# Scaling the attention probabilities by gate over row sum before their transposes, instead of scaling the product with the values after it

## What was changed

Each probability tile is multiplied in place by its row's gate over row sum before it is transposed: the long tile by ScalarE (`long_scale`), the short one by VectorE (`unit_scale`, which also makes the scale of the unit in three small operations). The transposes wait for these scalings. The widened scales, their transposes and evacuations and the multiplication behind the product are gone; the high and low parts are taken from the product's PSUM tile directly. The probabilities have three buffers instead of two. On VectorE the scaling of unit u+1 stands ahead of the row maxima of unit u+2. The gates are made before the first unit's scaling, the sixth value projection is issued ahead of the scores, and the first two projections of the fill ahead of the first transposes.

```diff
@@ -178,11 +177,10 @@
 
         ve = [w_reg(f"ve{b}", [P, CHUNKS, E * EH]) for b in range(B - 1)] + [main("ve_last", [P, CHUNKS, E * EH])]
         UC = CHUNKS + 1
-        pr = [main(f"pr{r}", [P, UC * P]) for r in range(2)]
+        PR = 3
+        pr = [main(f"pr{r}", [P, UC * P]) for r in range(PR)]
         RT = 3
         prT = [main(f"prT{r}", [P, UC, P]) for r in range(RT)]
-        zb = [main(f"zb{r}", [P, 2, P]) for r in range(2)]
-        yf = [main(f"yf{r}", [P, 2, P]) for r in range(2)]
         y_last = [[main(f"y_{nm}{r}", [P, 2, P], F32R) for nm in ("hi", "lo")] for r in range(2)]
         X2_AT = sizes[0] - 2 * 4 * NT * D
         assert main.pos <= main.base + X2_AT, main.pos - main.base - X2_AT
...
@@ -334,18 +332,18 @@
 
             return pair_rows(w) if units[2 * w][1] == EPAIRS - 1 else ()
 
-        AHEAD = [v0[5], fill[0].pop(0)]
-        order += [("att", 0), ("att", 1)] + AHEAD
+        AHEAD, fill[0] = fill[0], []
+        order += [("att", 0), ("att", 1)] + AHEAD + [("att", 2)]
         for u_ in range(NU + 3):
             if u_ < NU:
                 order += [("prT", u_, 0), ("prT", u_, 1)]
-                if u_ + 2 < NU:
+                if 0 < u_ < NU - 2:
                     order.append(("att", u_ + 2))
                 order += fill[u_]
             if u_ % 2 == 0 and u_ >= 4:
                 order += [("x2", n) for n in x2_after(u_ // 2 - 2)]
             if u_ % 2 == 0 and 2 <= u_ <= NU:
-                order += [("zb", u_ // 2 - 1), ("pv", u_ // 2 - 1)]
+                order.append(("pv", u_ // 2 - 1))
             order += mix.get(u_, [])
         X2_LAST = x2_after(NW - 1)[-1]
         order += h1_order[TM:]
...
@@ -885,11 +885,11 @@
                 key = ("att", u_)
                 ps = wait_filled(act, key)
                 act.wait_ge(max_ok, u_ + 1)
-                if u_ >= 2:
-                    after_pe(act, ("prT", u_ - 2, 1))
+                if u_ >= PR:
+                    after_pe(act, ("prT", u_ - PR, 1))
                 for k_, i, c0 in unit_tiles(u_):
                     cols = slice(c0, c0 + (i + 1) * P)
-                    last = nc.scalar.activation(pr[u_ % 2][:, cols], ps[:, cols], ACT.Exp,
+                    last = nc.scalar.activation(pr[u_ % PR][:, cols], ps[:, cols], ACT.Exp,
                                                 bias=negmax[:, u_, k_:k_ + 1], accum_out=rowsum[:, u_, k_:k_ + 1])
                 last.then_inc(free(key), 1)
 
...
@@ -901,18 +901,12 @@
                 nc.scalar.activation(prT[u_ % RT][:, 4:UC, :], ps[:, 0:(UC - 4) * P].rearrange("p (a t) -> p a t", t=P),
                                      ACT.Copy).then_inc(free(key), 1)
 
-            def zb_evac(w):
-                ps = wait_filled(act, ("zb", w))
-                if w >= 2:
-                    after_read(act, ("pv", w - 2))
-                nc.scalar.activation(zb[w % 2][:, :, :], ps[:, 0:2 * P].rearrange("p (a t) -> p a t", t=P), ACT.Copy)\
-                    .then_inc(free(("zb", w)), 1)
-
             def y_hi(w):
-                after_read(act, ("pv", w))
+                ps = wait_filled(act, ("pv", w))
                 if x2_after(w) and x2_after(w - 2):
                     after_pe(act, ("x2", x2_after(w - 2)[-1]))
-                nc.scalar.activation(y_parts(w)[0], yf[w % 2][:, :, :], ACT.Copy).then_inc(y_hi_ok, 1)
+                nc.scalar.activation(y_parts(w)[0], ps[:, 0:2 * P].rearrange("p (a t) -> p a t", t=P), ACT.Copy)\
+                    .then_inc(y_hi_ok, 1)
 
             def x2_hi(n):
                 ps = wait_filled(act, ("x2", n))
...
@@ -925,18 +919,30 @@
                 nc.scalar.activation(h1[0][:, b, m, :], ps[:, 0:D], ACT.Relu).then_inc(h1_hi_ok, 1)
 
             after_read(act, ("xT", NT - 1))
+            def long_scale(u_):
+
+                k_, i, c0 = unit_tiles(u_)[0]
+                cols = slice(c0, c0 + (i + 1) * P)
+                act.wait_ge(pscale_ok, u_ + 1)
+                nc.scalar.activation(pr[u_ % PR][:, cols], pr[u_ % PR][:, cols], ACT.Copy,
+                                     scale=pscale[:, u_, k_:k_ + 1]).then_inc(long_ok, 1)
+
+            gate_exp(0)
             softmax_exp(0)
-            v_evac(v0[5])
+            long_scale(0)
             for u_ in range(NU + 3):
                 if u_ + 1 < NU:
                     softmax_exp(u_ + 1)
                 if u_ % 2 == 1 and 3 <= u_ < NU - 1:
                     y_hi((u_ - 3) // 2)
                 if u_ == 0:
-                    gate_exp(0)
+                    for key in AHEAD:
+                        qk_hi(key)
                 if u_ < NU:
                     prT_evac(u_)
-                    for key in (AHEAD[1:] if u_ == 0 else []) + fill[u_]:
+                    if u_ + 1 < NU:
+                        long_scale(u_ + 1)
+                    for key in fill[u_]:
                         (qk_hi if key[0] == "qkproj" else v_evac)(key)
                     if u_ in GATES_AT[1:]:
                         gate_exp(GATES_AT.index(u_))
...
@@ -1261,40 +1265,27 @@
                 nc.vector.tensor_copy(prT[u_ % RT][:, 0:4, :],
                                       ps[:, 0:4 * P].rearrange("p (a t) -> p a t", t=P)).then_inc(free(key), 1)
 
-            def prob_scale(w):
-
-                after_read(dve, ("att", 2 * w))
-                after_read(dve, ("att", 2 * w + 1))
-                p = units[2 * w][1]
-                nc.vector.tensor_scalar(pscale[:, w, :, :], rowsum[:, 2 * w:2 * w + 2, :], 1e-9, None, ALU.add)\
-                    .then_inc(pstep, 1)
-                dve.wait_ge(pstep, 2 * w + 1)
-                nc.vector.reciprocal(pscale[:, w, :, :], pscale[:, w, :, :]).then_inc(pstep, 1)
-                dve.wait_ge(pstep, 2 * w + 2)
-                if w >= 2:
-                    after_pe(dve, ("zb", w - 2))
-                for k_ in range(2):
-                    n = pair_rows(w)[k_]
-                    last = nc.vector.tensor_tensor(pwide[w % 2][:, k_, :, :],
-                                                   pscale[:, w, :, k_:k_ + 1].to_broadcast([P, 2, EH]),
-                                                   gate[:, n, 2 * p:2 * p + 2].unsqueeze(2).to_broadcast([P, 2, EH]),
-                                                   ALU.mult)
-                last.then_inc(pscale_ok, 1)
-
-            def y_scale(w):
-
+            def unit_scale(u_):
+
+                after_read(dve, ("att", u_))
+                _, p, _, e = units[u_]
+                nc.vector.tensor_scalar(pscale[:, u_, :], rowsum[:, u_, :], 1e-9, None, ALU.add).then_inc(pstep, 1)
+                dve.wait_ge(pstep, 2 * u_ + 1)
+                nc.vector.reciprocal(pscale[:, u_, :], pscale[:, u_, :]).then_inc(pstep, 1)
+                dve.wait_ge(pstep, 2 * u_ + 2)
+                nc.vector.tensor_tensor(pscale[:, u_, :], pscale[:, u_, :], gate[:, tile_slice(u_ // 2), 2 * p + e],
+                                        ALU.mult).then_inc(pscale_ok, 1)
+                k_, i, c0 = unit_tiles(u_)[1]
+                cols = slice(c0, c0 + (i + 1) * P)
+                dve.wait_ge(pscale_ok, u_ + 1)
+                nc.vector.tensor_scalar(pr[u_ % PR][:, cols], pr[u_ % PR][:, cols], pscale[:, u_, k_:k_ + 1], None,
+                                        ALU.mult).then_inc(short_ok, 1)
+
+            def y_lo(w):
                 ps = wait_filled(dve, ("pv", w))
-                after_read(dve, ("zb", w))
-                if w >= 2:
-                    dve.wait_ge(y_lo_ok, w - 1)
-                nc.vector.tensor_tensor(yf[w % 2][:, :, :], ps[:, 0:2 * P].rearrange("p (a t) -> p a t", t=P),
-                                        zb[w % 2][:, :, :], ALU.mult).then_inc(free(("pv", w)), 1)
-
-            def y_lo(w):
-                after_read(dve, ("pv", w))
                 dve.wait_ge(y_hi_ok, w + 1)
                 hi, lo = y_parts(w)
-                rest(lo, yf[w % 2][:, :, :], hi, y_lo_ok)
+                rest(lo, ps[:, 0:2 * P].rearrange("p (a t) -> p a t", t=P), hi, free(("pv", w)))
 
             x2_count = [0]
 
...
@@ -1317,21 +1308,24 @@
                 ps = wait_filled(dve, key)
                 nc.vector.tensor_tensor(u[:, n, :], ps[:, 0:D], as_f32(x2[0][:, n, :]), ALU.add).then_inc(free(key), 1)
 
+            gates_rank(0)
             softmax_max(0)
             softmax_max(1)
-            gates_rank(0)
+            gates_norm(0)
+            unit_scale(0)
+            softmax_max(2)
             for u_ in range(NU + 3):
-                if u_ - 1 in GATES_AT:
+                if u_ - 1 in GATES_AT[1:]:
                     gates_norm(GATES_AT.index(u_ - 1))
-                if u_ % 2 == 1 and u_ < NU:
-                    prob_scale(u_ // 2)
                 if u_ < NU:
                     prT_evac(u_)
                 if u_ % 2 == 1 and 3 <= u_ < NU - 1:
                     y_lo((u_ - 3) // 2)
-                if u_ + 2 < NU:
+                if u_ + 1 < NU:
+                    unit_scale(u_ + 1)
```

(34 more changed lines are left out.)

## What the kernel has to compute

```python
logits = x @ w_gate
topk = np.argpartition(-logits, K, axis=-1)[..., :K]        # K = 2
sel = np.take_along_axis(logits, topk, axis=-1)
w = np.exp(sel - sel.max(-1, keepdims=True))
w /= w.sum(-1, keepdims=True) + 1e-09
for e in range(E):                                          # E = 4
    q, k, v = x @ wq[e], x @ wk[e], x @ wv[e]
    scores = np.where(causal, -1e9, scale * (q @ k.transpose(0, 2, 1)))
    a = np.exp(scores - scores.max(-1, keepdims=True))
    a /= a.sum(-1, keepdims=True) + 1e-09
    ye = a @ v @ wo[e]
    for kk in range(K):
        out += (topk[:, :, kk] == e)[..., None] * w[:, :, kk:kk + 1] * ye
```

## Where the time went without the edit

| what | us |
|---|---|
| time, median of 3 runs | 352.32 |
| lowest run | 352.13 |
| the profiled execution's own time | 352.09 |
| its span | 350.3 |
| TensorE matmuls busy | 341.5 (97%) |
| VectorE busy | 195.4 (56%) |
| ScalarE busy | 166.9 (48%) |
| exponentials (48 on ScalarE) | 30.1 |
| row maxima (48 on VectorE) | 27.6 |

### One profiled run, no edit

How to read it: one execution, slowest core, us unless ns; L and a number is a source line. 1 busy time by engine, 2 the same in 40 slices (tenths; PEclk the granted TensorE clock), 3 DMA queues, 4 the chain that set the end, 5 groups by cost and what they waited for, 6 DMA issues and landing times.

```text
span 350.3 us, 7515 instructions
## 1 busy us (share of the span) xinstructions
PE 341.5 (97%) x2900; PEld 301.8 (86%) x2900; DVE 195.4 (56%) x450; ACT 166.9 (48%) x380; POOL 62.3 (18%) x81
## 2 busy tenths in 40 slices
PE   7999999999899999999999999999999999999996
PEld 3788888899789889888889998898989999898986
DVE  7689998867995886877964446221213112141213
ACT  8566768556687776666674366321212121111210
POOL 2265444121012222000014435110000000000000
PEclk9999999999999999999999999999999999999999
DMA  6968536100221420140003414100002000020002
GB/s 168 280 209 256 184 94 161 50 0 2 45 92 46 98 87 0 30 107 4 2 2 82 132 43 117 35 2 0 0 2 75 2 0 0 2 75 0 2 0 75
DMA packets 12322, 22.38 MB, mean 64 GB/s; under 512 B 1408, under 2 KB 8672, under 8 KB 12288
## 3 DMA queue, kind: packets, MB, share of 16 engines
q1 hardware_dynamic: 12288, 21.92, 21.7%
HBM read 17.59 MB, written 1.97 MB: 56 GB/s over the span
## 4 chain that ended last, share of the span: by engine, by line
PE 88%; DVE 4%; ACT 3%; DMA 2%; issue 2%; SPq 1%; POOL 0%; DVEq 0%; POOLq 0%; ACTq 0%
PE psS L1695 18%; PE psB L1402 17%; PE psBcell L1402 15%; PE psS L1402 8%; PE psBcell L1455 4%; PE psS L1429 3%; PE psBcell L1614 3%; PE psBcell L1597 3%; PE psB L1614 2%; PE psB L1597 2%; PE psBcell L1447 2%; PE psS L1491 1%; PE psS L1498 1%; PE psS L1493 1%; DMA vone<-in_v 1%
## 5 line engine op out<-in xcount | busy, mean ns | idle before, releaser
L1695 PE MATMUL psS<-w_ch_hi,rT_lo 128*128 128x320 f32 x144 | 44.5, 309 | 0.0
L1695 PE MATMUL psS<-w_ch_lo,rT_hi 128*128 128x320 f32 x144 | 44.4, 309 | 0.0
L1695 PE MATMUL psS<-w_ch_hi,rT_hi 128*128 128x320 f32 x144 | 44.3, 308 | 0.0
L1389 DVE SCALAR_TENSOR_TENSOR rT_lo<-psB,rT_hi 128x512 fp32r<-128x512 f32 x18 | 12.4, 692 | 51.3 <-ACT rT_hi L993 51.3
L1389 DVE SCALAR_TENSOR_TENSOR rT_lo<-psBcell,rT_hi 128x512 fp32r<-128x512 f32 x18 | 12.4, 692 | 45.4 <-ACT rT_hi L993 45.4
L993 ACT ACTIVATE rT_hi<-psB 128x512 fp32r<-128x512 f32 x18 | 10.8, 600 | 52.0 <-PE psB L1402 52.0
L892 ACT ACTIVATE pr<-psS,negmax 128x768 f32<-128x768 f32 (+5 forms) x48 | 30.1, 638 | 10.0 <-issue 5.3
L993 ACT ACTIVATE rT_hi<-psBcell 128x512 fp32r<-128x512 f32 x18 | 10.8, 600 | 49.7 <-PE psBcell L1402 49.7
L643 POOL TENSOR_TENSOR w_ch_lo<-raw,w_ch_hi 128x640 fp32r<-128x640 f32 (+1 forms) x10 | 16.8, 1679 | 72.6 <-ACT w_ch_hi L736 72.5
L1402 PE MATMUL psS<-ks,qs 128*128 128x512 f32 (+3 forms) x128 | 29.3, 353 | 0.4 <-DVE qs L1166 0.4
L1252 DVE TENSOR_REDUCE negmax<-psS 128x1 f32<-128x768 f32 (+5 forms) x48 | 27.6, 617 | 2.5 <-PE psS L1587 2.5
(11 more groups left out here) (314 smaller groups left out, 872.7 us busy)
## 6 DMA issues: line engine op xcount, KB each, us to landing
kq<-in_k_q SPq DMA_DIRECT2D x24, 160.0 KB
ks<-ks SPq DMA_DIRECT2D x6, 384.0 KB, 4.4
vone<-in_v SPq DMA_DIRECT2D x12, 164.0 KB
knat<-in_kn SPq DMA_DIRECT2D x12, 160.0 KB
sig<-in_og SPq DMA_DIRECT2D x6, 320.0 KB, 6.4
raw<-in_w_ch SPq DMA_DIRECT2D x6, 320.0 KB, 3.0
out_x<-fin SPq DMA_DIRECT2D x12, 160.0 KB, 1.8
raw<-in_w_tok SPq DMA_DIRECT2D x4, 384.0 KB, 3.3
```

The costliest lines, as they stand in the source:

```text
L1389: nc.vector.scalar_tensor_tensor(rT[t % RR][1][:, :], ps[:, :], 0.0, as_f32(rT[t % RR][0][:, :]), ALU.max, ALU.subtract).then_inc(free(key ...
L1695: last = nc.tensor.matmul(ps[:, 512 * (a % 2):512 * (a % 2) + D], lw, rw, start=(mm == 0 and j == 0), stop=(mm == CM - 1 and j == 2))
```

## Timing with the edit

Run time went up by 4.5%.

The changed kernel took 368.24 us (median of 4 runs) against 352.31 us before: a ratio of 1.045, 95% interval 1.044 to 1.047. That is 15.9 us slower, on the forecast side and 1.2 us above the end of the range.

A forecast was written before the change was run, and what follows sets the result against it. The prediction took TensorE to bound the attention before the change. It summed 352.3 us, 7.5 for pairs without fill and 2 more to 362 us, start and end about cancelling, with a range of 355 to 367.

The forecast's parts named there:

- the direction: Whole kernel: slower by over 2%, chance 0.70; within 2%, 0.26; faster by over 2%, 0.04.
- The saved transposes: Transposes of the widened scales leave each pair: some 0.31 us a pair, 3.7 us for twelve, the whole direct gain.
- The loop on VectorE without fill: Pairs without fill: VectorE and ScalarE's fixed order makes a pair 7.9 us against 5.68; three and a half lose 7.5 us.
- The filled stretch: Pairs with fill: TensorE's work nearly hides the loop, long scalings load ScalarE; loss 0 to 4 us net of saved transposes.
- The start: Start of the attention: first transposes now wait for gates and scales, which may lose 1 us.
- The end: End of the kernel: wins about as much as the start may lose, 1 us.

## Looking back

### Why the direction and the loop were right and the size too small

**The main cause.** The change puts the scaling of each unit into the fixed orders of VectorE and ScalarE, between the exponentials and the row maxima of the next unit, and TensorE, which was the bound, waits for it. With the scalings left out and the rest of the change kept, the kernel takes 350.1 us instead of 368.2: they cost 18.1 us, and what the change saves is 2 us net, against 352.1 before in those runs. Where no projections fill the gaps, TensorE was busy for all of 17.1 us before and for 17.2 of 22.0 after.

**The saved transposes: right, a little over-sized.** The forecast took 0.31 us for a pair, from the start of the two transposes to that of the product. With no scaling in the kernel a pair without fill took 5.50 us instead of 5.68, about 0.2. In the eleven pairs together it gained 4.6 us, where 0.31 for each makes 3.4; but that kernel lacks all work on scales, so the 4.6 are not the transposes' alone.

**The loop on VectorE without fill: right in mechanism, a little over-sized, and its total right in part by luck.** The forecast said that maxima, exponentials, scale and next maxima close a loop of 3.5 us, of 4.4 us in every second unit where the low part stands in it, and that three and a half pairs lose 2.2 us each, 7.5 us (the product is 7.7). The trace shows 3.41 and 4.15 us from maxima to maxima, and the three pairs without fill lost 1.0, 2.2 and 1.7 us, 4.9 together. The last five pairs did lose 7.5 us (41.5 against 34.0), but 2.5 of it lie in the fourth, only half of which is without fill and in which the clock fell (below). Three edits support the mechanism. With the long scaling cut to 128 columns the steps were 3.48 and 4.21 us, as in the changed kernel for the same units, so its length is not in them. Sending the scalings to tiles that nobody reads, with transposes waiting for the exponentials alone, left them too (4.09 and 3.40), so TensorE's wait is not the cause but where it shows; it was worth 3.8 us of the whole. Moving the low part behind the maxima turned the long step into 3.54 and gained 1.0 us in the three pairs without fill. VectorE is only 75% busy there (16.6 of 22.0 us); it is its order that is full. The Trainium skill, page "PSUM — Partial Sum Buffer", section "Engine vs sequencer instructions", says that the queues of ScalarE, VectorE and GpSimd are strictly first in, first out; the trace agrees: the maxima at 180.18 follow the short scaling at 179.98 and not the scores, which were done at 179.6.

**The loop is not alone.** Reordering VectorE's list to cut it gave nothing back in the whole. With the low part taken last the kernel took 368.9 us: the low part holds the product's slot in PSUM longer, TensorE waits over 8 us for low parts, and the filled pairs lose 3.0. With the row maxima ahead of the scale it took 386.6 us: they wait for scores that TensorE makes behind its transposes. With TensorE's scores ahead of the transposes as well it took 371.6 us. With the scale made from the unit before, the transposes waiting for no scaling, the work kept and the low part last, it took 366.3 us. So no single wait is the price: order alone is worth many us (the maxima moved ahead cost 18), and so is the length of the scaling (5.9 on 128 columns). How the 18.1 us divide stays open, because the run that cut the waits had the low part moved too; that the added work would cost as much with nothing waiting for it is not excluded.

**The filled stretch: in the forecast's bounds, above its middle.** It said 0 to 4 us net and took 2; the six pairs lost 3.2. Against the kernel with no scaling they lost 6.0. ScalarE's long scaling counts here: on 128 columns instead of all, 3.1 us came back in these pairs and 5.9 us in all. Part may be a delay of VectorE that the forecast did not see (2.3 us, last section); no run shows its share.

**The start: the step that failed.** The forecast gave it 1 us for gates and scales. It lost 4.0. In ScalarE's list the evacuation of two projections issued ahead, 1.98 us, stands between the second unit's exponentials and its long scaling; TensorE stalled for 3.46 us, its granted clock fell to 0.50 (1.2 GHz) and stayed there for some 3 us, in which seven transposes took 1.76 us instead of 0.98. With one of the projections moved behind the first transposes and the other evacuated earlier, the wait ahead of those transposes was 0.62 us, the clock stayed up, the first product came 2.0 us earlier and the kernel took 366.4 us. So the stall that this order makes is worth 2.0 of the 4.0 us, and the forecast had no term for it. The other 2.0 are not settled. With the order mended TensorE still waits 0.81, 0.62 and 0.78 us ahead of transposes for long scalings, which is the forecast's own term; but with no scaling at all the start was 2.1 us later than before too, waiting 2.6 us for slots that the same projections hold, with the clock at 0.50 from 93 to 96 us. The Trainium skill, "TensorE: Matmul & The Clock Gate", Part 1, says that the array's clock falls to 1.2 GHz when TensorE has been idle and rises again with work; the trace agrees, with 0.50 after the stall and 1.00 again from 99 us.

**The end: the other step that failed.** The forecast let it win about 1 us without a reason, and it lost 0.8 behind the last product. With no scaling 0.6 of that is there too (159.3 against 158.7), so most of it does not come from the scalings; what makes it was not settled. Ahead of the last two products, in the five last pairs, the clock dips a second time, 0.50 from 194 to 197 us behind a 1.91 us wait for a long scaling: matmuls of 320 columns start 0.27 us apart there instead of 0.15. With the long scaling on 128 columns the clock stayed up there, and the fourth of the five pairs took 8.4 us instead of 9.4.

Together, with the loss of the five pairs set against the forecast's 7.5: 3.0 us too little at the start, 1.8 at the end and 1.2 in the filled stretch make the 6 us between 362 and 368.2.

### What to carry to other kernels

When work is moved into an engine's fixed order, add up the circle from one unit's instruction to the same instruction of the next, through all engines and through the PSUM slots that it frees; an engine that is 75% busy can still be full in its order. Read the start by itself, since a list that works in the steady state can put the wrong evacuation ahead of the first units, and a long stall there also costs clock. Before moving an instruction to break one loop, look for the chain that is next in length: here, with the low part last, one lay 0.06 us behind.

### What the runs showed of the hardware

A small VectorE instruction can be stretched by a GpSimd one. The first of the three scale operations takes 0.17 us, but in five units 0.33 to 0.77. Each time a GpSimd subtraction of weights runs, and the VectorE instruction ends within 0.03 us of its end; one of the five, on the timeline of the changed kernel (start, duration):

```profile
110.54 1.84 POOL L642 TENSOR_TENSOR w_tok_lo<-raw,w_tok_hi 128x768 fp32r<-128x768 f32 x1 [7.02 <-ACT w_tok_hi L735]
...
111.63 0.77 DVE L1272 TENSOR_SCALAR pscale<-rowsum 128x2 f32<-128x2 f32 x1 [0.89 <-ACT pr L892]
```

110.54 + 1.84 = 112.38 and 111.63 + 0.77 = 112.40. The five add 2.3 us to VectorE's order (0.16, 0.60, 0.47, 0.47 and 0.60), all in the filled stretch; before the change the same kind of instruction never took over 0.17 us. In the kernel with the start reordered, where the first of the five comes 2.4 us earlier, its end moves with that of the GpSimd instruction (101.14 and 101.11). The Trainium skill, "SBUF — State Buffer", section "SBUF: two separate sides", says that VectorE and GpSimd share one pair of ports, that a VectorE instruction in a two-port mode or with two SBUF inputs and a GpSimd instruction lock it against each other for a whole instruction, and that the later one waits. The five ends agree with it, though the traces do not show in which mode the small operation ran, and no run here took the GpSimd work away.
